# Attention thresholds from two lists of 288 scores instead of one list of 576

## What was changed

VectorE first takes the larger of score n and score n + 288 (`larger`), for both heads. GpSimd finds the smaller of each two by integer arithmetic on the same bits, first plus second minus larger (`smaller`). The 32 largest of the list of larger ones come in seven operations of 288 elements for each head (`high_op`), the 16 largest of the smaller ones in three (`low_op`), and two small operations (`thresholds`) find from both lists the 32nd largest of all 576. The smaller list gives at most 16 of the top 32, since each of its members has a larger partner. `tops_at` now counts 23 operations of VectorE a step instead of 14.

```diff
--- before.py
+++ after.py
@@ -97,9 +97,22 @@
 N_SMALL = len(SMALL)
 
 
-def tops_at(u, i, op):
-
-    return 14 * u + 2 * op + i + 1
+def top_order():
+
+    order = ["larger"]
+    for op in range(2 * TOPK // 8 - 1):
+        order += [("hi", i, op) for i in range(2)]
+        if op >= 4:
+            order += [("lo", i, op - 4) for i in range(2)]
+    return {key: n + 1 for n, key in enumerate(order + ["lesser", "threshold"])}
+
+
+TOP_ORDER = top_order()
+LOW = TOPK // 2
+
+
+def tops_at(u, *key):
+    return len(TOP_ORDER) * u + TOP_ORDER[key if len(key) > 1 else key[0]]
 
 
 def at_least(eng, sem, value):
@@ -174,7 +187,11 @@
         QB = sb("q_T_blocks", [P, 2, HP, P], stack=att)
         VA = sb("v_rows", [P, HP, KB + 1, 2 * D], stack=att)
         SS = sb("scores", [P, 3, 2, S], stack=att)
-        WK = sb("scores_left", [P, 2, S], stack=att)
+        HI = sb("larger_scores", [P, 2, HALF], stack=att)
+        HL = sb("larger_left", [P, 2, HALF], stack=att)
+        LO = sb("smaller_scores", [P, 2, HALF], stack=att)
+        LT = sb("low_tops", [P, 2, LOW + 1], stack=att)
+        LS = sb("lesser", [P, 2, LOW + 1], stack=att)
         TOP = sb("tops", [P, 3, 2, TOPK], stack=att)
         TC = sb("top_consts", [P, 3, 2, 2], stack=att)
         EX = sb("probs", [P, 3, 2 * S], stack=att)
@@ -204,7 +221,7 @@
         HTP = [HO[:, 1, :], MI[:, 0, :]]
 
-                 "tops_done consts_done below_done masked_done exps_done den_done rden_done probs_ready probsT_done "
+                 "sums_done smaller_done tops_done consts_done below_done masked_done exps_done den_done rden_done probs_ready probsT_done "
                  "probsT_copied hidden_filled hidden_copied y_filled y_copied reduced_done cos_done gated_done "
                  "route_chain sub_ready og_ready route_exp table_ready addr_ready "
                  "table_written rows_ready ids_cleared experts_loaded xgT_filled xgT_copied "
@@ -327,12 +344,13 @@
             const(pool.iota(base[:], [[CAP, E]], base=0, channel_multiplier=0, **exact))
             const(pool.iota(pair[:, :, 0], [[P, NT]], base=0, channel_multiplier=1))
             const(pool.memset(table_init[:, :, 1], 0))
+            const(pool.memset(LT[:, :, 0:1], -NEG))
             const(pool.iota(table_init[:, :, 0], [[0, ROWS // P]], base=NOBODY, channel_multiplier=0))
             pool.wait_ge(s["const_ready"], n_const[0])
             pool.dma_start(table.rearrange("(p s) w -> p s w", p=P), table_init[:]).then_inc(s["table_written"], 16)
 
             def consts(u):
-                pool.wait_ge(s["tops_done"], tops_at(u, 1, 6))
+                pool.wait_ge(s["tops_done"], tops_at(u, "threshold"))
                 at_least(pool, s["exps_done"], 2 * (u - 2))
                 nc.gpsimd.tensor_tensor(TC[:, u % 3, :, :], TOP[:, u % 3, :, 0:TOPK:TOPK - 1],
                                         factors[:].unsqueeze(1).to_broadcast([P, 2, 2]), ALU.mult).then_inc(s["consts_done"], 1)
@@ -342,6 +360,17 @@
                 pool.wait_ge(s["below_done"], 2 * u + i + 1)
                 ex = EX[:, u % 3, i * S:(i + 1) * S]
                 nc.gpsimd.tensor_tensor(ex, SS[:, u % 3, i, :], ex, ALU.subtract).then_inc(s["masked_done"], 1)
+
+            def smaller(u):
+                pool.wait_ge(s["scores_copied"], u + 1)
+                first, second = (SS[:, u % 3, :, g * HALF:(g + 1) * HALF].bitcast(I32) for g in range(2))
+                if u >= 1:
+                    pool.wait_ge(s["tops_done"], tops_at(u - 1, "lo", 1, 2))
+                nc.gpsimd.tensor_tensor(LO[:].bitcast(I32), first, second, ALU.add).then_inc(s["sums_done"], 1)
+                pool.wait_ge(s["sums_done"], u + 1)
+                pool.wait_ge(s["tops_done"], tops_at(u, "larger"))
+                nc.gpsimd.tensor_tensor(LO[:].bitcast(I32), LO[:].bitcast(I32), HI[:].bitcast(I32),
+                                        ALU.subtract).then_inc(s["smaller_done"], 1)
 
             def denominators(u):
                 pool.wait_ge(s["exps_done"], 2 * u + 2)
@@ -364,6 +393,8 @@
             for st in range(LOOP):
                 if 0 <= st - 1 < NS:
                     consts(st - 1)
+                if st < NS:
+                    smaller(st)
                 if 0 <= st - 2 < NS:
                     denominators(st - 2)
                 if 0 <= st - 1 < NS:
@@ -571,21 +602,40 @@
         def _(dve):
             V = nc.vector
 
-            def top_op(u, i, op):
-
-                rnd = op // 2
-                top = TOP[:, u % 3, i, rnd * 8:rnd * 8 + 8]
-                src = SS[:, u % 3, i, :] if op < 2 else WK[:, i, :]
+            def larger(u):
+                dve.wait_ge(s["scores_copied"], u + 1)
+                at_least(dve, s["smaller_done"], u)
+                V.tensor_tensor(HI[:], SS[:, u % 3, :, 0:HALF], SS[:, u % 3, :, HALF:S], ALU.max).then_inc(s["tops_done"], 1)
+
+            def high_op(u, i, op):
+                top = TOP[:, u % 3, i, op // 2 * 8:op // 2 * 8 + 8]
                 if op == 0:
-                    if i == 0:
-                        dve.wait_ge(s["scores_copied"], u + 1)
+                    dve.wait_ge(s["tops_done"], tops_at(u, "larger"))
                     at_least(dve, s["consts_done"], u - 2)
                 else:
-                    dve.wait_ge(s["tops_done"], tops_at(u, i, op - 1))
+                    dve.wait_ge(s["tops_done"], tops_at(u, "hi", i, op - 1))
+                src = HI[:, i, :] if op < 2 else HL[:, i, :]
                 if op % 2 == 0:
                     V.max(top, src).then_inc(s["tops_done"], 1)
                 else:
-                    V.match_replace(WK[:, i, :], top, src, NEG).then_inc(s["tops_done"], 1)
+                    V.match_replace(HL[:, i, :], top, src, NEG).then_inc(s["tops_done"], 1)
+
+            def low_op(u, i, op):
+                top = LT[:, i, 1 + op // 2 * 8:9 + op // 2 * 8]
+                if op == 0:
+                    dve.wait_ge(s["smaller_done"], u + 1)
+                else:
+                    dve.wait_ge(s["tops_done"], tops_at(u, "lo", i, op - 1))
+                if op % 2 == 0:
+                    V.max(top, LO[:, i, :]).then_inc(s["tops_done"], 1)
+                else:
+                    V.match_replace(LO[:, i, :], top, LO[:, i, :], NEG).then_inc(s["tops_done"], 1)
+
+            def thresholds(u):
+                dve.wait_ge(s["tops_done"], tops_at(u, "lo", 1, 2))
+                V.tensor_tensor(LS[:], TOP[:, u % 3, :, TOPK - 1:LOW - 2:-1], LT[:], ALU.min).then_inc(s["tops_done"], 1)
+                dve.wait_ge(s["tops_done"], tops_at(u, "lesser"))
+                V.tensor_reduce(TOP[:, u % 3, :, TOPK - 1], LS[:], AX.X, ALU.max).then_inc(s["tops_done"], 1)
 
             def reciprocals(u):
                 dve.wait_ge(s["den_done"], u + 1)
@@ -603,12 +653,19 @@
                                        op0=ALU.mult, op1=ALU.add).then_inc(s["reduced_done"], 1)
 
             def attention(st):
+                if st < NS:
+                    larger(st)
                 for op in range(7):
                     for i in range(2):
                         if st < NS:
-                            top_op(st, i, op)
+                            high_op(st, i, op)
                         if op == 2 and i == 1 and 0 <= st - 2 < NS:
                             reciprocals(st - 2)
+                    if op >= 4 and st < NS:
+                        for i in range(2):
+                            low_op(st, i, op - 4)
+                if st < NS:
+                    thresholds(st)
 
             def folds(st):
                 for i in (2, 4):
```

## The program it belongs to

```python
scores = scale * np.matmul(q, k.transpose(0, 1, 3, 2))            # rows of 576
kth = np.partition(scores, -32, axis=-1)[..., -32:-31]            # the 32nd largest
scores = np.where(scores >= kth, scores, -1000000000.0)
attn = np.exp(scores - np.max(scores, axis=-1, keepdims=True))
attn = attn / (np.sum(attn, axis=-1, keepdims=True) + 1e-09)
x = heads_side_by_side(np.matmul(attn, v))                        # 2304 x 512
h = x @ w_in                                                      # 2304 x 2048
y = (h * np.cos(h)) @ w_out                                       # 2304 x 512
...
# each token of y goes to one of 8 experts: relu(y @ w1[e]) @ w2[e], weighted by two gates
```

## Baseline

| | |
|---|---|
| median of 3 runs | 1325.62 us (1324.1 to 1325.67) |
| profiled execution, its own time | 1327.44 us |
| its span in the profile | 1325.6 us |
| TensorE busy | 1217.7 us (92%) |
| VectorE busy | 867.3 us (65%) |
| ScalarE busy | 660.9 us (50%) |
| GpSimd busy | 558.1 us (42%) |
| granted clock of TensorE, 0 to 100 us | 0.90 |
| granted clock of TensorE, 150 to 800 us | 1.00 |

### Profiler output for the unedited kernel

The page is one execution under the profiler, slowest core; times in us unless marked ns, Lnnn a source line. Parts: engine busy times, 40 slices in busy tenths (PEclk is TensorE's granted clock), DMA queues, the critical chain, the costliest instruction groups (busy, mean ns, idle before and its releaser), DMA issues. The chain is left out here.

```text
span 1325.6 us, 19554 instructions
## 1 busy us (share of the span) xinstructions
PE 1217.7 (92%) x6770; PEld 805.3 (61%) x6771; DVE 867.3 (65%) x1722; ACT 660.9 (50%) x1000; POOL 558.1 (42%) x622
## 2 busy tenths in 40 slices
PE   2688999999999999999999999980799999999996
PEld 1466777777777777777877777750344444444443
DVE  7999999899999999999999997103111111111110
ACT  3466767777777777777777777320011111111110
POOL 2445555555565656565455656215211111111120
PEclk9888999999999999999999999995899999999999
DMA  9000011100001000010100000030432444351000
GB/s 351 11 10 16 17 41 37 36 1 17 27 29 48 27 16 11 16 40 26 48 17 17 9 1 9 9 143 1 156 115 77 155 161 147 113 188 33 23 6 0
DMA packets 31633, 73.15 MB, mean 55 GB/s; under 512 B 5658, under 2 KB 5658, under 8 KB 31040
## 3 DMA queue, kind: packets, MB, share of 16 engines
q1 hardware_dynamic: 25984, 62.43, 13.2%
q0 software_dynamic: 5568, 9.65, 2.3%
HBM read 64.55 MB, written 11.45 MB: 57 GB/s over the span
## 5 line engine op out<-in xcount | busy, mean ns | idle before, releaser
L586 DVE MAX8 tops<-scores_left 128x8 f32<-128x576 f32 x432 | 304.2, 745 | 0.0
L818 PE MATMUL dense_banks<-x_T,weights 128*128 128x128 f32 x2304 | 275.3, 278 | 7.1 <-ACT x_T L481 5.8
L818 PEld LDWEIGHTS dense_banks<-x_T,weights 128*128 128x128 f32 x2304 | 264.1, 193 | 15.4 <-ACT x_T L481 10.0
L828 PE MATMUL dense_banks<-weights,h_T 128*128 128x512 f32 x576 | 259.1, 593 | 0.2 <-ACT y_rows_sb L492 0.2
L344 POOL TENSOR_TENSOR probs<-scores,probs 128x576 f32<-128x576 f32 x144 | 201.4, 1420 | 33.1 <-ACT probs L447 33.1
L588 DVE MATCH_REPLACE8 scores_left<-tops,scores_left 128x576 f32<-128x576 f32 x288 | 211.4, 741 | 0.0
L918 PE MATMUL dense_banks<-weights,expert_h_T 128*128 x400 | 183.8, 592 | 0.0
L899 PE MATMUL score_banks<-weights,x_gathered_T 128*128 x400 | 182.3, 599 | 1.0 <-DVE x_gathered_T L721 1.0
L828 PEld LDWEIGHTS dense_banks<-weights,h_T 128*128 128x128 f32 x576 | 103.9, 190 | 104.2 <-issue 103.8
L362 POOL TENSOR_TENSOR h_T<-h_T,reduced_h 128x512 f32<-128x512 f32 x72 | 107.1, 1508 | 83.1 <-ACT reduced_h L506 83.0
L461 ACT COPY scores<-score_banks 128x1152 f32<-128x1152 f32 x72 | 80.6, 1119 | 123.2 <-PE score_banks L766 103.6
(11 more groups left out here) (138 smaller groups left out, 1418.1 us busy)
## 6 DMA issues: line engine op xcount, KB each, us to landing
weights<-in_moe_w SPq DMA_DIRECT2D x16, 2048.0 KB, 11.4
k_T<-in_k_T SPq DMA_DIRECT2D x16, 320.0 KB, 3.2
v_rows<-in_v_blocks SPq DMA_DIRECT2D x16, 320.0 KB, 3.3
y_rows<-y_rows_sb SPq DMA_DIRECT2D x18, 256.0 KB, 2.1
q_T<-in_q_tiles SPq DMA_DIRECT2D x16, 256.0 KB, 3.2
weights<-in_moe_w_in SPq DMA_DIRECT2D x1, 4096.0 KB, 16.7
weights<-in_moe_w_out SPq DMA_DIRECT2D x1, 4096.0 KB, 24.6
q_T_blocks<-in_q_mixed SPq DMA_DIRECT2D x2, 512.0 KB, 3.5
```

The source lines that it names most:

```text
L586: V.max(top, src).then_inc(s["tops_done"], 1)
L818: last = MM(HO[:, 0, j * P:(j + 1) * P], win[:, kd, f * P:(f + 1) * P], XT[:, t % 2, kd, :], start=kd == 0, stop=kd == KD - 1)
L828: last = MM(HO[:, 1, :], HS[:, t % 2, f, :], wout[:, f, :], start=f == 0, stop=f == NF - 1)
```

## Measured

Slower: a run takes 0.63% more time than it did.

The changed kernel took 1333.22 us (median of 4 runs, 1332.86 to 1334.76) beside 1325.57 us for the kernel before on the same chip: ratio 1.0063, 95% interval 1.0045 to 1.008. The span of the profiled execution grew from 1325.6 to 1331.5 us, 5.9 us and not 7.65, since the profiled execution of the kernel before (1327.44 us) was 1.9 us slower than its median.

The account below looks back on a forecast made before the run. VectorE alone was taken to bound the early steps (3 to 9 us saved), then TensorE, with both full before (1 to 4 more): about 8 us off 1325.62, so 1317.5 us, range 1308 to 1328.

Parts of the forecast that it names:

- VectorE's new step: VectorE's searches on halved lists: a step of 9.0 to 9.5 us instead of 9.84, saving 0.3 to 0.8 us.
- the larger-of-two: VectorE's added operation over 576 elements, put at 0.7 to 1.2 us a step.
- the two small threshold operations with the reciprocal: Small VectorE operations in each new step, put at 0.4 us together.
- GpSimd's integer operations: Two added GpSimd operations of 576 elements, about 1.42 us each, 2.8 us a step.
- The rival: Integer operations take twice the time or delay the masks; 11 us steps grow about 0.3, to 1340 us; slower: 0.18.
- GpSimd's added load, which was to make the masks late: Slower case's other branch: integer operations delay masks and the ScalarE copies TensorE waits for; 1340 us; slower: 0.18.
- GpSimd stays under TensorE's step: GpSimd, with 2.8 us a step added, totals some 9 us, under TensorE's step of about 11 us.
- the smaller scores come in time: GpSimd's smaller scores are wanted only after ten list operations, 4 us into the step, so should be ready.
- In the first eleven steps the saving counts in full: Before TensorE fills, in the first eleven or so steps, VectorE's saving shortens the run by 3 to 9 us.
- the old step: VectorE's whole step before the change, taken as 9.84 us: 8 searches, 6 replacements and a reciprocal.
- Then TensorE sets the pace: After the first eleven or so steps TensorE becomes the limit, and 1 to 4 us more are gained.
- The idle time before the dense products: TensorE's idle time before its dense products, 7.1 us in the whole run, mostly for ScalarE's copies.

## Review

### Why the prediction was wrong

The forecast was 1317.5 us (1308 to 1328), faster by about 8; the time was 1333.22 us, slower by 7.65.

**The main cause** is a wait that the change makes by its order on GpSimd, and it makes up about four fifths of what lies between this kernel and the same work in a better order. Two integer operations of 1.41 us were put ahead of the small operation on the sums, and VectorE needs the sums in the middle of its searches. It waited 35.6 us in 40 places (11.8 us in 6 before). With these sums put ahead of the integer operations, and nothing else, the kernel took 1320.05 us beside 1325.51 us for the kernel before; with the reciprocal put later on VectorE and GpSimd left alone, 1324.54 beside 1327.93. As ratios to the kernel before, the changed kernel has 1.0063, the late reciprocal 0.9975 and the sums moved 0.9954. The rest is time for which VectorE's operations are held up beside GpSimd's (below); removing that for one small operation alone left a loss (1330.99 beside 1325.51).

Point by point:

- *VectorE's new step was forecast at 9.0 to 9.5 us.* Its work is that: 9.05 us with the wait removed in either way. Searches start 0.36 us apart and replacements about 0.43 (forecast 0.37 and 0.43); the larger-of-two took 0.75 us (0.7 to 1.2), and the two small threshold operations with the reciprocal 0.54 (0.4).
- *GpSimd's integer operations at about 1.42 us each.* Measured 1.41. The rival, twice that time, did not occur, and GpSimd's added load, which was to make the masks late, wasn't the way either: with the integer operations cut to 8 columns the kernel took 1320.16 us, the same as with them whole behind the sums. This rival also had every step of TensorE's stretch grow by about 0.3 us, to 1340 us (61 such steps would make 18 us, and 1344). A step of an ordinary tile did grow by 0.31 us, by another way, so that agreement is luck; and the time stayed below 1340 because the tiles around a change of batch took less than before.
- *GpSimd stays under TensorE's step, and the smaller scores come in time.* True (117.75 busy of 150 us), and beside the point: this is the step that failed. It asked when the inserted operations' own result is wanted, not what stands behind them in GpSimd's order. Behind them were the sums, which VectorE wants 3.2 us into its step now that the lists are half as long; constants (0.64 us, 0.20 before) and integer operations let them come only at 4.0 us. Before, the sums had only the constants in front of them, and VectorE came to them 4.1 us into its step.
- *In the first eleven steps the saving counts in full, 3 to 9 us.* The forecast took the old step, 9.84 us, from the full stretch; in the start it was 9.70. The steps there grew to 9.95 us: the wait cost 0.90 us a step (0.82 of it idle) and the saving was 0.65. With the wait gone, the eighth step came 5.3 us earlier than before, so the size was right and the sign was lost to this one wait.
- *Then TensorE sets the pace and 1 to 4 us more come.* VectorE went on setting it: 46.17 us for the four steps of a tile, where TensorE's floor is 44.92. This is 1.25 us a tile worse, and nearly all of the measured loss, since at the eighth step the changed kernel was only 0.27 us behind. Had VectorE fallen below, nothing would have come in these tiles either: the kernel before stood at this floor (44.92 us), and so did the kernel with the sums moved. That kernel was 5.8 us ahead of the kernel before at the eleventh step and 7.2 at the 28th and at the last, so about 1.4 us of the 1 to 4 came, on the way into the full stretch. The idle time before the dense products, which the forecast counted on, is ScalarE's copy at the start of each tile and didn't shrink (5.8 us before, 5.8 with the sums moved).
- *What it left out altogether* is that an operation of VectorE can last longer beside one of GpSimd. `lesser`, the VectorE operation of 34 elements with two inputs that takes the lesser of two lists, was counted within 0.4 us with its neighbours. Where it meets GpSimd's two-input product of the dense layer it lasts mostly 1.15 us instead of 0.20, 31 times, 28.5 us in all. With an operation of one input in its place (the comparison with the larger list left out) the kernel took 1330.99 us, ratio 1.003 instead of 1.0063, and a tile 45.53 us: most of the time held moved on to the next operation. The second of the two operations that make the cosine's argument (L652, two inputs, 1024 elements) starts right behind the added integer operation and takes 2.47 us; with that integer operation cut to 8 columns it took 1.27 us in the same place. The hold-ups and the wait feed each other, since each time saved ahead of the product is partly spent being held there. Removing the wait alone left tiles of 45.55 us, so in an ordinary tile the two were worth the same; in the first steps only the wait counts. Three kernels reached 44.92: the one with the sums moved, where `lesser` got ahead of the product, the same with `lesser` replaced as well, and the one with 8 columns, where `lesser` was still long once a tile but L652 was shorter. So it is the sum of the wait and of all held operations that has to fall, not one of them. Why moving the sums shifts `lesser` ahead of the product is read from that kernel's timeline only, and wasn't tried by itself.

The Trainium skill, page "SBUF — State Buffer", section "Who interferes with whom", says that a VectorE instruction with two SBUF inputs contends with a GpSimd instruction that reads SBUF, that `tensor_reduce` never does on this chip, and that the one that starts first holds the other fully. The traces agree: in the changed kernel `lesser` started at 511.91 us in the midst of the product and ended at 513.07, within 0.1 us of the product's end (513.01), and the reduction that took its place in another run lasted 187 to 190 ns in all 72 steps.

### What to carry to other kernels

When work is put into an engine's order, look up who waits for each operation that now stands behind it, not only who waits for the new result; an engine with 20% to spare can still be late with a 0.2 us operation. When operations on one side are made shorter, everything that they used to hide is wanted sooner: recompute at which microsecond each value from another engine is wanted. And before counting a saving, measure the floor of the next engine: here it was 44.92 us a tile, and already reached, so only what lies ahead of the full stretch could be won.

### What was not expected of the hardware

- A VectorE operation of 34 elements took up to 1.3 us, six times its usual 0.20, when GpSimd was in a two-input operation; when it was replaced, the hold-up moved to the next operation. That one, L650, which makes integers of 1024 values for the cosine (one input), had means of 684 ns in the changed kernel, 1331 with the one-input operation ahead of it and 1589 with the reciprocal later, with the same data sizes, the longer the earlier it met the product. L652 behind it had 2.47 us beside GpSimd's integer operation of 576 elements and 1.27 us beside the same operation on 8 columns. The searches and replacements of 288 elements weren't held (means of 442 to 452 ns everywhere).
- It goes the other way too: GpSimd's constants, four elements, took 0.64 us beside VectorE's `larger` and ended 0.06 us after it, where they had taken 0.20 in the kernel before.
- Half the elements do not halve a search: 745 ns at 576 elements, 447 ns at 288. From one start to the next it is 0.67 and 0.36 us, nearly half, since the rest of the duration overlaps with the next one.
- GpSimd's two-input operation on 576 elements costs the same in int32 as in float, 1.41 us.
